# Two feed-forward layers behind a causal mix: moving operands read in four or eight parts in turn instead of two

### Which function is being tuned?

```python
w = softmax(weight, axis=-1)                       # 8 heads x 7 taps
out = np.einsum('hk,bskhg->bshg', w, x_unf)        # causal 7-tap mix along the tokens
x = out.reshape(8192, 192)
h = x @ moe_w_in;  g = h * (1 / (1 + exp(-h)))     # SiLU
x = g @ moe_w_out
h = x @ moe2_w_in; g = where(h > 0, h, exp(min(h, 0)) - 1)   # ELU
out = g @ moe2_w_out
```

### Which lines change?

`in_turn` takes the number of parts: four in both products of the first layer and in the first product of the second layer, eight in the last product. The element at position i of a part is followed by position i of the next part; with two parts neighbours in the read lie 256 elements apart, with four 128, with eight 64. `as_made` and `by_sixteen`, which reordered the tokens in three operations at the end of a first-layer stage, are gone; these operations read and write straight on.

```diff
-        def in_turn(moving):
-            return moving.rearrange("p (half n) -> p n half", half=2)
-
-        def as_made(ordered):
-            return ordered.rearrange("p (lo hi) -> p hi lo", lo=16)
-
-        def by_sixteen(made):
-            return made.rearrange("p (hi lo) -> p hi lo", lo=16)
+        def in_turn(moving, parts):
+            return moving.rearrange("p (part n) -> p n part", part=parts)
@@ ScalarE, x2_hi_a
-                eng.activation(as_made(x_of(chunk(s))[:, 0, :]), by_sixteen(main[:, :]), ACT.Copy)\
+                eng.activation(x_of(chunk(s))[:, 0, :], main[:, :], ACT.Copy)\
                    .then_inc(s_first1, 1)
@@ VectorE, sum_tail
-                if layer(s) == 0:
-                    eng.tensor_tensor(as_made(tail[LOW, :]), by_sixteen(bank_y(s)[HIGH, :]),
-                                      by_sixteen(tail[HIGH, :]), ALU.add).then_inc(s_tail, 1)
-                else:
-                    eng.tensor_tensor(tail[LOW, :], bank_y(s)[HIGH, :], tail[HIGH, :], ALU.add).then_inc(s_tail, 1)
+                eng.tensor_tensor(tail[LOW, :], bank_y(s)[HIGH, :], tail[HIGH, :], ALU.add).then_inc(s_tail, 1)
@@ VectorE, x2_low_a
-                eng.tensor_tensor(as_made(x[:, 1, :]), by_sixteen(main[:, :]),
-                                  as_made(x[:, 0, :].bitcast(F32)), ALU.subtract).then_inc(s_x2lo, 1)
+                eng.tensor_tensor(x[:, 1, :], main[:, :], x[:, 0, :].bitcast(F32), ALU.subtract).then_inc(s_x2lo, 1)
@@ TensorE, first
-                return eng.matmul(hidden_part(u, t), wt, in_turn(mv), start=start, stop=stop)
+                return eng.matmul(hidden_part(u, t), wt, in_turn(mv, 4), start=start, stop=stop)
@@ TensorE, second
-                                  in_turn(tile[rows, v % NG, t * TOK:(t + 1) * TOK]),
+                                  in_turn(tile[rows, v % NG, t * TOK:(t + 1) * TOK], 8 if layer(s) else 4),
```

### What does the profiler show before the change?

One profiled execution on the slowest core, in us unless ns is written; L12 is line 12 of the kernel. 1 busy time (PEld: TensorE's weight loads), 2 busy tenths in 40 slices (PEclk: granted clock), 3 DMA queues, 4 the chain that ended last, 5 costly groups with the idle time before them and its releaser, 6 DMA issues.

```text
span 1042.4 us, 22418 instructions
## 1 busy us (share of the span) xinstructions
PE 1022.5 (98%) x9252; PEld 949.7 (91%) x9252; DVE 804.6 (77%) x960; ACT 803.7 (77%) x925; POOL 193.7 (19%) x142
## 2 busy tenths in 40 slices
PE   9999999999999999999999999999999999999998
PEld 7899999888899998888889999888888999988886
DVE  8998678777978866867887976687789887667766
ACT  8787778878668767887867776878786776787885
POOL 0100014333200001433310000243331000033332
PEclk9999999999999999999999999999999999999999
DMA  6330000001000000000100000000011000000000
GB/s 183 92 87 14 5 1 2 17 16 32 16 17 17 17 1 1 4 14 16 32 16 17 17 17 1 1 16 1 17 32 31 2 1 2 2 1 16 17 6 26
DMA packets 19956, 21.45 MB, mean 21 GB/s; under 512 B 4496, under 2 KB 14736, under 8 KB 19856
## 3 DMA queue, kind: packets, MB, share of 16 engines
q1 hardware_dynamic: 19552, 19.64, 7.1%
q10 hardware_dynamic: 304, 0.40, 0.1%
HBM read 13.74 MB, written 6.29 MB: 19 GB/s over the span
## 4 chain that ended last, share of the span: by engine, by line
PE 84%; DVE 7%; issue 4%; ACT 3%; SPq 1%; DMA 1%; DVEq 0%; ACTq 0%
PE hid L900 42%; PE ring L933 42%; DVE glo L702 2%; DVE g L715 1%; DVE mixa L602 1%; ACT g L549 1%; ACT g L547 1%; DVE main L753 0%; DVE tail L752 0%; DMA stg<-w_in 0%; DVE wi L641 0%; DVE stg L715 0%; ACT stg L547 0%; SPq L334 0%; ACT tail L455 0%
## 5 line engine op out<-in xcount | busy, mean ns | idle before, releaser
L900 PE MATMUL hid<-xs,wi 64*128 64x512 f32 x4335 | 869.1, 378 | 7.3 <-DVE g L715 3.0
L933 PE MATMUL ring<-ghi,wo 64*128 64x512 f32 x3054 | 766.0, 378 | 7.3 <-DVE main L753 6.2
L900 PEld LDWEIGHTS hid<-xs,wi 64*128 64x128 f32 x4335 | 695.7, 187 | 43.4 <-issue 5.9
L933 PEld LDWEIGHTS ring<-ghi,wo 64*128 64x128 f32 x3054 | 486.1, 186 | 30.5 <-DVE main L753 7.4
L933 PE MATMUL ring<-glo,wo 64*128 64x512 f32 x1084 | 396.4, 377 | 0.0
L387 POOL TENSOR_TENSOR gsum<-glo 128x512 fp32r<-128x512 f32 x127 | 184.3, 1451 | 774.5 <-DVE glo L702 774.5
L702 DVE TENSOR_TENSOR glo<-g,ghi 128x1024 fp32r<-128x1024 f32 x214 | 261.9, 1224 | 76.1 <-ACT ghi L516 75.9
L933 PEld LDWEIGHTS ring<-glo,wo 64*128 64x128 f32 x1084 | 201.6, 186 | 6.8 <-DVE glo L730 0.4
L542 ACT ACTIVATE g<-hid 128x1024 f32<-128x1024 f32 x126 | 128.7, 1022 | 76.9 <-PE hid L900 74.3
L933 PE MATMUL ring<-gsum,wo 64*128 64x512 f32 x476 | 179.7, 378 | 0.0
L516 ACT ACTIVATE ghi<-g 128x1024 fp32r<-128x1024 f32 x127 | 133.6, 1052 | 55.2 <-PE ring L933 54.4
(11 more groups left out here) (78 smaller groups left out, 556.2 us busy)
## 6 DMA issues: line engine op xcount, KB each, us to landing
stg<-w_in SPq DMA_DIRECT2D x16, 256.0 KB, 3.4
outT<-main SPq DMA_DIRECT2D x16, 256.0 KB, 2.0
xa<-x_rows SPq DMA_DIRECT2D x15, 259.0 KB, 3.1
outT<-tail SPq DMA_DIRECT2D x16, 128.0 KB, 2.3
xb<-x_rows SPq DMA_DIRECT2D x30, 65.5 KB, 2.9
stg<-w_out SPq DMA_DIRECT2D x16, 96.0 KB, 2.5
stg<-w_out SPq DMA_DIRECT2D x16, 64.0 KB, 2.3
stg<-w_out SPq DMA_DIRECT2D x16, 32.0 KB, 2.4
```

Source lines behind the costliest of these rows:

```text
L900: return eng.matmul(hidden_part(u, t), wt, in_turn(mv), start=start, stop=stop)
L933: return eng.matmul(to, wo[layer(s)][rows, j, k:k + P], in_turn(tile[rows, v % NG, t * TOK:(t + 1) * TOK]), start=rows != LOW and j == 0 a ...
```

### How long did it take before?

| what | us |
|---|---|
| median of 3 runs | 1042.84 (1042.36 to 1046.69) |
| profiled execution, its own time | 1044.74 |
| its span | 1042.4 |
| PE (TensorE matmul) busy | 1022.5 (98%) |
| PEld (weight load) busy | 949.7 (91%) |
| DVE (VectorE) busy | 804.6 (77%) |
| ACT (ScalarE) busy | 803.7 (77%) |
| POOL (GpSimd) busy | 193.7 (19%) |
| granted TensorE clock, mean | 0.996 of full speed |

### Faster or slower?

The kernel now needs 50.1% more time.

| kernel | median us | range, runs |
|---|---|---|
| before | 1044.76 | 1042.36 to 1047.1, 4 |
| after | 1568.1 | 1568.0 to 1568.39, 4 |

The ratio is 1.501, 95% interval 1.4966 to 1.5054. The changed kernel is half as slow again: 523 us more.

A forecast was written before the change was run, and what follows sets the result against it. TensorE was taken as the limit, with matmuls keeping their price; four changes of layer at half a microsecond each gave 1042.8 - 2 = 1040.8 us, range 1034 to 1046.

The forecast's parts named there:

- TensorE bounds this kernel: Whole kernel: TensorE was taken as the limit, busy for 1022.5 of the 1042.4 us.
- The moving operand is already read with a jump between neighbours, little is lost; I expect the same pitch with four and eight parts: All 9252 matmuls: with four and eight parts they keep their price, one about every 0.217 us.
- 12% for slower: Whole kernel: chance 0.12 of being slower, beside 0.68 for within 0.5% and 0.20 for faster by over 0.5%.
- Reads hit the memory less evenly, or collide, 1% more pitch, 1051 us: Moving-operand reads 64 to 128 elements apart: pitch 0.219 us, adding 10 us; slower overall had chance 0.12.
- The copies fall to 693, 730 and 740 ns: Three first-layer stage-end operations, from 1063, 1125 and 1135 ns: about 12 us off VectorE, 6 us off ScalarE.
- Half a microsecond at each of four changes of layer gives 2 us: Changes of layer, where reordered operations precede the ELU in VectorE's queue: shorter TensorE waits save 2 us.
- the named wait: After first-layer stages: TensorE waits 3.0 us in all for the ELU, queued behind reordered operations on VectorE.
- The reverse could happen too, 1.5% to win: Matmul reads: the pitch could improve instead, since 0.217 us leaves some 1.5% to win; faster overall had 0.20.

### Why was the prediction wrong?

It said 1040.8 us with a range of 1034 to 1046; 1568.1 us came, 50% more.

The cause is the pace at which TensorE reads its moving operand, the one that streams past the loaded weights. With two parts in turn, matmuls of 512 columns start every 0.216 us on a row half; with four parts every 0.28 us, and with eight parts every 0.49 us. With matmuls alone in a kernel and the other engines idle, the same patterns cost the same. Counted over 128 units (of 36 matmuls) of each layer, a unit went from 3.90 us to 5.05 us in the first layer and to 6.89 us in the second, which makes 530 us, and the measured difference is 523 us. With two parts put back and the copies left straight the kernel took 1043.2 us, with four parts in every product 1330.1 us, and with eight in the last product and two elsewhere 1352.0 us.

Point by point:

- "TensorE bounds this kernel": right, and that is why a slower read hit in full. Of after's 1566.3 us TensorE is busy 1561.3.
- "The moving operand is already read with a jump between neighbours, little is lost; I expect the same pitch with four and eight parts": this is the step that failed. It took "every read jumps" for the property that sets the price, and since two parts have it and run at full pace, it extended the pace to any number of parts. The runs showed a price for each pattern instead: 0.216 us with two parts, 0.28 with four, 0.49 with eight, whether neighbours in the read lie 64 or 256 elements apart. Two parts are the best case of all (0.215 us, even better than the plain read's 0.234 alone and 0.225 in the kernel), not a sample of a slow pattern that happens to be free. Why this is so is in part open: an account in which even and odd places are read as two trains, each the faster the more of its reads in a row lie close together, fits the plain read, two parts and the steps, but for four parts it would give 0.45 us unless a train can go to and fro between two places at little cost, which no run tests by itself. The trace of the kernel before could not tell this, since every product of its two layers reads in two parts; without a row for another pattern the step should have carried far more doubt than 12% for slower.
- "Reads hit the memory less evenly, or collide, 1% more pitch, 1051 us": the right side, but no row bounded it by 1%; the size was picked, not read. Both reasons in it are refuted: matmuls alone, with the other engines idle, show the same 0.28 and 0.49 us, and two parts 64 elements apart take the 0.216 us of two parts 256 apart.
- "The copies fall to 693, 730 and 740 ns": measured 693, 622 (ScalarE) and 691 ns (VectorE). Right in direction and roughly in size. With only the copies straightened VectorE was busy 12.9 us less and ScalarE 6.1 us less, as forecast (12 and 6 us).
- "Half a microsecond at each of four changes of layer gives 2 us": with only the copies straightened the kernel gained 1.0 us, ratio 0.999 (0.9982 to 0.9999), half of the forecast. The prediction counted 3.0 us of waiting for the ELU and overlooked 1.1 us more, in the units where the ELU writes into another tile. These 4.1 us fell to 3.3, so the named wait did shrink, by 0.8 us; but TensorE's waits in all were 15.5 us before and 15.7 us after, so the gain can't be put down to it.
- "The reverse could happen too, 1.5% to win": no pattern tried went below 0.215 us.

Putting the tokens in order without copies works where each pair of parts is the two halves of a group of 16 tokens: 1042.7 us, 0.19% under the kernel before (interval 0.08% to 0.3%). With groups of four tokens it is 1081.5 us, and with a plain read 1081.4 us.

### What carries over to other kernels?

Where TensorE is the limit, the access pattern of a moving operand is part of its price: time the exact pattern in a kernel of bare matmuls before building on it, and don't carry the price of one stride to another. For four and eight parts the bare kernel gave the whole kernel's pitch; for the plain read it gave 0.234 us where the whole kernel had 0.225, so the last word is the whole kernel's. For fp32r, two contiguous parts read in turn were the fastest of all, 3.5% of the whole kernel's time better than a plain read, and the parts may lie as close as 4 to 8 elements; four parts cost about 30% more and eight more than double. In bf16 two parts of 256 elements already cost more than double (0.484 us against the plain read's 0.216), so the trick must not be taken over there as it is; read in runs of eight elements, or swapped inside groups of four, bf16 matmuls kept the plain read's duration (376 ns).

### What did the runs show of the hardware beside that?

- A contiguous fp32r moving operand isn't read at full pace: 0.234 us for 512 columns in a kernel of matmuls alone and 0.225 in the whole kernel, at a granted clock of 1.00, where 512 columns at 2.4 GHz are 0.213 us. The Trainium skill, TensorE: Matmul & The Clock Gate, section "Wait — 56ns, not 53.3ns?", gives 215.7 ns between back-to-back matmuls of 512 columns; two parts in turn meet it here (0.215), and so does plain bf16 (0.216), the plain fp32r read does not. Plain fp32 takes 0.86 us, four times 0.215.
- Matmuls held up by their reads kept their duration when the granted clock fell. The windows of bf16 in four and in eight parts have a clock of 0.63 and 0.50, and within each pattern shortest, median and longest lie within 2%. The last two rows are eight parts in fp32r on both halves at a clock of 1.00, and on the low half alone at 0.63, from two kernels:

```profile
161.00:176.00 15.00, 15.00 (x38) 2.10 (x36) 0.00 (x0) 0.00 (x0) 0.63 0.00 0
178.00:194.00 16.00, 16.00 (x38) 2.25 (x36) 0.00 (x0) 0.00 (x0) 0.50 0.00 0
...
L94 PE MATMUL bank<-bf_four,wb x40: 1022/1038/1040, 160.4 to 176.8; 64*128 64x512 bf16 x40
L94 PE MATMUL bank<-bf_eight,wb x40: 1033/1037/1037, 177.7 to 194.1; 64*128 64x512 bf16 x40
...
L94 PE MATMUL bank<-eight,w x40: 663/663/721, 39.9 to 49.3; 64*128 64x512 f32 x40
```

```profile
L105 PE MATMUL bank<-low_eight,w x20: 663/664/738, 175.8 to 185.1; 64*128 64x512 f32 x20
```

- The two row halves read apart. A second-layer unit with eight parts on one product and two on the other took 6.34 us, the sum of the two prices (9 x 0.216 + 9 x 0.49 = 6.35 us), and matmuls with two parts started 0.22 us apart on one half while matmuls with eight started 0.48 us apart on the other. A matmul on all 128 rows takes as long as a pair of 64 side by side (0.489 us with eight parts).
